# Folding the two key squares of an attention unit into one, from query block five on

## What was changed

From query block five on (index 4), except the block that begins a sequence pair (index 9), a unit is folded: after the scores DVE copies, under a mask, one square's valid triangle over the other's invalid one, and bias, exponential and division work on one square of 128 keys per head. PE turns two squares instead of four. ACT copies 256 columns, and DVE then makes from them a second copy that keeps only the part below the diagonal (`keep_below`). Since the first product of the weighing now runs over the whole folded square with the own block's values v(n), and the second over the kept part with the block before, v(n-1) is replaced by v(n-1) - v(n) once per block (`values_less`). The weighing moves from the start of a slot to behind the slot's first product, and waits for both new steps.

```diff
+FOLD = 4
+def folded(n):
+    return n >= FOLD and n % SEQ != 0
...
                 def copy_t(i):
...
+                    if folded(i // HP):
+                        act.activation(pT[:, i % HP, 0:2 * P], t_of(i)[:, 0:2 * P], ACT.Copy).then_inc(t_copied, 1)
+                        return
...
                 def add_bias(i):
...
+                    if folded(i // HP):
+                        own = i // HP % SEQ % 2 * P
+                        both = s_of(i)[:].rearrange("p (s c) -> p s c", s=2)
+                        above = before[:].bitcast(U16).rearrange("p (s c) -> p s c", s=1).broadcast_to([P, 2, P])
+                        dve.copy_predicated(both[:, :, own:own + P], above, both[:, :, P - own:2 * P - own]
+                                            ).then_inc(selected, 1)
...
+                        dve.wait_ge(selected, folded_before(i // HP) * HP + hp + 1)
+                        for s in range(2):
+                            done = dve.tensor_tensor_reduce(
+                                out=x_sc[:, i % XS, s, 0:P], in0=both[:, s, own:own + P],
+                                in1=nbias[:, 2 * hp + s, 2 * P:3 * P], scale=-SCALE, scalar=3.0e38,
+                                op0=ALU.add, op1=ALU.min, accum_out=least[:, hp, s:s + 1])
+                        done.then_inc(biased, 1)
+                        return
...
                 def normalise(i):
-                    keys, hp = keys_of(i // HP)[0], i % HP
+                    keys, hp = width_of(i // HP), i % HP
...
+                def keep_below(i):
+                    hp = i % HP
+                    dve.wait_ge(t_copied, i + 1)
+                    both = pT[:, hp, :].rearrange("p (m s c) -> p m s c", m=2, s=2)
+                    dve.tensor_tensor(both[:, 1], both[:, 0],
+                                      low_half[:].rearrange("p (s c) -> p s c", s=1).broadcast_to([P, 2, P]), ALU.mult
+                                      ).then_inc(masked, 1)
+
+                def values_less(n):
+                    dve.wait_ge(v_in[n % VS], (n // VS + 1) * 16)
+                    dve.wait_ge(pv_done, n)
+                    dve.tensor_tensor(v_sb[:, (n - 1) % VS, :], v_sb[:, (n - 1) % VS, :], v_sb[:, n % VS, :],
+                                      ALU.subtract).then_inc(v_less, 1)
+
+                def unfold(i):
+                    if i - TURN - 1 < UNITS and folded((i - TURN - 1) // HP):
+                        keep_below(i - TURN - 1)
+                    if i % HP == 0 and folded(i // HP - 1):
+                        values_less(i // HP - 1)
...
                         if i is not None and i < UNITS:
                             add_bias(i)
+                        if i is not None:
+                            unfold(i)
...
+                        if t == 0 and c == 1:
+                            dve.tensor_tensor(nbias[:, :, 2 * P:3 * P], nbias[:, :, P:2 * P], nbias[:, :, 0:P],
+                                              ALU.max).then_inc(bias_folded, 1)
...
                     for s in range(2):
-                        for j in range(keys_of(i // HP)[0] // P):
-                            at_ = (2 * s + j) * P
+                        for j in range(width_of(i // HP) // P):
+                            at_ = s * P if folded(i // HP) else (2 * s + j) * P
                             done = pe.transpose(t_of(i)[:, at_:at_ + P], x_sc[:, i % XS, s, j * P:(j + 1) * P],
                                                 ident[:])
...
+                    if folded(n):
+                        pe.wait_ge(masked, folded_before(n) * HP + HP)
+                        pe.wait_ge(v_less, folded_before(n) + 1)
+                        for hp in range(HP):
+                            for j, b in enumerate((n, n - 1)):
+                                for s in range(2):
+                                    done = pe.matmul(o_bank[s * D:(s + 1) * D, hp * P:(hp + 1) * P],
+                                                     v_sb[:, b % VS, hp * P + s * D:hp * P + (s + 1) * D],
+                                                     pT[:, hp, (2 * j + s) * P:(2 * j + s + 1) * P],
+                                                     start=(j == 0), stop=(j == 1))
+                        done.then_inc(pv_done, 1)
+                        return
...
                 def mlp_slot(t, c, i):
                     if i is not None:
-                        if t >= 1 and c == 4:
-                            pe.wait_ge(x2T_ready, t * BLK1)
-                        if t >= 1 and c == 9:
-                            pe.wait_ge(mask_ready, t)
-                        if t >= 1 and c == 14:
-                            pe.wait_ge(placed, t)
-                        before_mlp(i)
+                        if i < UNITS:
+                            scores(i)
...
                         first_product((ring_a(0, c), ring_a(1, c)), (x_hi[t % 2], x_lo[t % 2]), TOK1,
                                       h_bank[c % 2]).then_inc(h_ready, 1)
                     if i is not None:
+                        if t >= 1 and c == 4:
+                            pe.wait_ge(x2T_ready, t * BLK1)
+                        if t >= 1 and c == 9:
+                            pe.wait_ge(mask_ready, t)
+                        if t >= 1 and c == 14:
+                            pe.wait_ge(placed, t)
+                        weigh_in_slot(i)
                         after_mlp(i)
```

More of the change, by code:

```diff
@@ L8 @@
 F32, F32R, BF16 = mybir.dt.float32, mybir.dt.float32r, mybir.dt.bfloat16
-I32, U32 = mybir.dt.int32, mybir.dt.uint32
+I32, U32, U16 = mybir.dt.int32, mybir.dt.uint32, mybir.dt.uint16
 ALU = mybir.AluOpType
@@ L104, in keys_of, with width_of, folded_before @@
     return 2 * P, (0 if i % 2 else P), ((n - 1, n) if i % 2 else (n, n - 1))
+def folded(n):
+    return n >= FOLD and n % SEQ != 0
+def width_of(n):
+    return P if folded(n) else keys_of(n)[0]
+def folded_before(n):
+    return sum(folded(m) for m in range(n))
 def build(nc, a, out):
@@ L135, in build @@
         before_f = sb("before_f", [P, P], F32)
+        low_half = sb("low_half", [P, P], F32)
         iota_e = sb("iota_e", [P, BLK1, E], F32)
@@ L252, in build @@
         s_ready = sem("s_ready")
+        selected = sem("selected")
         biased = sem("biased")
+        bias_folded = sem("bias_folded")
+        masked = sem("masked")
+        v_less = sem("v_less")
         exp_done = sem("exp_done")
@@ L326, in build @@
         STEPS = 22
-        CONSTS = 11
+        CONSTS = 12
         WHOLE_AB = T1 * C1
@@ L403, in _ @@
                 consts = ((sb_scale, "scale_bias"), (w_route, "w_route"), (pick, "pick"), (noise, "noise"),
-                                 (before_f, "before"), (iota_e, "iota_e"), (region, "region"),
+                                 (before_f, "before"), (low_half, "low_half"), (iota_e, "iota_e"), (region, "region"),
                                  (iota_g, "iota_g"), (edge, "edge"), (token, "token"),
@@ L858, in add_bias @@
                         dve.wait_ge(nbias_cast, 2 * hp + 2)
+                    if folded(i // HP):
[4 more added lines that the diff above has]
+                                            ).then_inc(selected, 1)
+                        if i == FOLD * HP:
+                            dve.wait_ge(bias_folded, 1)
+                        dve.wait_ge(selected, folded_before(i // HP) * HP + hp + 1)
[6 more added lines that the diff above has]
+                        return
                     for s in range(2):
@@ L1308, in weigh_values, with weigh_in_slot @@
                     done.then_inc(pv_done, 1)
-                def before_mlp(i):
-                    if i >= WEIGH and (i - WEIGH) % HP == 0 and i > LEAD + 1:
+                def weigh_in_slot(i):
+                    if (i - WEIGH) % HP == 0 and i > LEAD + 1:
                         weigh_values((i - WEIGH) // HP)
-                    if i < UNITS:
-                        scores(i)
                 def after_mlp(i):
@@ L1594, in constants @@
         "before": np.triu(np.ones((P, P), np.float32), 1),
+        "low_half": np.tril(np.ones((P, P), np.float32), -1),
         "iota_e": np.broadcast_to(experts, (P, BLK1, E)).copy(),
```

## The computation

```python
scores = scale * np.matmul(q, k.transpose(0, 1, 3, 2))        # 4 x 8 heads, 576 tokens, head size 64
bias = slopes[:, None, None] * (-np.abs(rel))[None, :, :]     # rel = query position - key position
mask = (rel >= 0) & (rel < 128)
scores = np.where(mask, scores + bias[None], -1000000000.0)
scores = scores - np.max(scores, axis=-1, keepdims=True)
attn = np.exp(scores)
attn = attn / (np.sum(attn, axis=-1, keepdims=True) + 1e-09)
out = np.matmul(attn, v)
```

## Baseline

| | before |
|---|---|
| time, median of 3 runs | 1060.98 us (1060.34 to 1061.49) |
| profiled execution, its own time | 1061.32 us |
| its span in the trace | 1059.5 us |
| mean granted TensorE clock | 0.995 |
| PE busy | 1037.1 us (98%) |
| DVE busy | 657.4 us (62%) |
| ACT busy | 483.2 us (46%) |
| PE busy between 280 and 360 us | 79.48 of 80 us |
| DVE busy between 280 and 360 us | 58.82 of 80 us |

### Its profile

How to read it: one execution, slowest core, us unless ns; L and a number is a source line. 1 busy time by engine, 2 the same in 40 slices (tenths; PEclk the granted TensorE clock), 3 DMA queues, 4 the chain that set the end, 5 groups by cost and what they waited for, 6 DMA issues and landing times.

```text
span 1059.5 us, 18148 instructions
## 1 busy us (share of the span) xinstructions
PE 1037.1 (98%) x5837; PEld 900.2 (85%) x5838; DVE 657.4 (62%) x1955; ACT 483.2 (46%) x994; POOL 118.0 (11%) x122
## 2 busy tenths in 40 slices
PE   8799999999999999999999999999999999999997
PEld 4588888898888888889888888888879889889896
DVE  6888767776877776764657755545545435536422
ACT  6776656665556555544445232333323323233211
POOL 0000000200010020020021011211121111111211
PEclk8999999999999999999999999999999999999999
DMA  6666754655554242232364524452423515324312
GB/s 183 173 190 200 242 166 140 186 170 171 169 172 125 85 154 86 71 101 79 120 229 162 177 71 154 130 171 77 160 97 107 187 64 187 127 70 136 113 50 100
DMA packets 76618, 147.08 MB, mean 139 GB/s; under 512 B 12029, under 2 KB 12797, under 8 KB 76417
## 3 DMA queue, kind: packets, MB, share of 16 engines
q1 hardware_dynamic: 67584, 125.95, 37.8%
q0 software_dynamic: 8960, 20.21, 5.4%
HBM read 125.13 MB, written 46.78 MB: 162 GB/s over the span
## 4 chain that ended last, share of the span: by engine, by line
PE 91%; DVE 4%; ACT 2%; issue 2%; DMA 1%; SPq 0%; DVEq 0%; POOL 0%; POOLq 0%; ACTq 0%
PE bank L1323 24%; PE bank L1325 23%; PE bank L1324 23%; PE bank L1484 8%; PE bank L1304 3%; PE bank L1291 2%; PE bank L1270 1%; PE bank L1492 1%; PE bank L1271 1%; PE bank L1418 1%; PE bank L1425 1%; DVE x_sc L860 1%; ACT x_sc L622 1%; DVE k_lo L848 1%; PE bank L1342 1%
## 5 line engine op out<-in xcount | busy, mean ns | idle before, releaser
L1323 PE MATMUL bank<-w_hi,g_hi 128*128 128x512 f32 x312 | 127.6, 409 | 1.4 <-DVE g_lo L1208 1.2
L1325 PE MATMUL bank<-w_hi,g_lo 128*128 128x512 f32 x312 | 122.7, 393 | 0.0
L1324 PE MATMUL bank<-w_lo,g_hi 128*128 128x512 f32 x312 | 122.0, 391 | 0.0
L680 ACT ACTIVATE relu<-bank 128x384 f32<-128x384 f32 x96 | 47.2, 491 | 151.5 <-PE bank L1325 151.5
L915 DVE SCALAR_TENSOR_TENSOR relu<-relu,sb_scale 128x384 f32<-128x384 f32 x96 | 59.2, 617 | 66.1 <-ACT relu L680 66.0
L544 POOL DMA_INDIRECT rows_scratch<-x,slot x36 | 39.3, 1090 | 501.3 <-DVE x L996 492.2
L781 ACT ACTIVATE g_hi<-bank 128x384 fp32r<-128x384 f32 x56 | 27.5, 491 | 141.6 <-PE bank L1325 141.6
L1175 DVE SCALAR_TENSOR_TENSOR g_lo<-bank,g_hi 128x384 fp32r<-128x384 f32 x56 | 31.2, 557 | 72.6 <-ACT g_hi L781 72.4
L622 ACT ACTIVATE x_sc<-x_sc,least 128x256 f32<-128x256 f32 (+1 forms) x144 | 69.9, 488 | 12.9 <-DVE least L860 12.6
L791 ACT ACTIVATE relu<-bank 128x512 f32<-128x512 f32 x34 | 20.3, 598 | 115.8 <-PE bank L1484 115.8
L909 DVE TENSOR_TENSOR w_now_lo<-stage_a,w_now_hi 128x1024 fp32r<-128x1024 f32 x48 | 58.7, 1224 | 19.1 <-ACT w_now_hi L674 18.8
(11 more groups left out here) (215 smaller groups left out, 2776.4 us busy)
## 6 DMA issues: line engine op xcount, KB each, us to landing
stage_a<-in_w_first SPq DMA_DIRECT2D x92, 256.0 KB, 3.0
stage_a<-in_w_second SPq DMA_DIRECT2D x92, 256.0 KB, 3.2
qk_raw<-in_qk SPq DMA_DIRECT2D x144, 128.0 KB, 2.7
y_scratch<-in_blank SPq DMA_DIRECT2D x13, 768.0 KB, 6.5
stage_b<-in_w_first SPq DMA_DIRECT2D x28, 256.0 KB, 3.0
stage_b<-in_w_second SPq DMA_DIRECT2D x28, 256.0 KB, 3.8
rows_scratch<-in_blank SPq DMA_DIRECT2D x8, 774.0 KB, 6.6
rows<-rows_scratch SPq DMA_DIRECT2D x8, 774.0 KB, 6.8
```

The costliest lines, as they stand in the source:

```text
L680: act.activation(relu[:, (t * C1 + c) % GR, :], h_bank[c % 2][:, 0:TOK1], ACT.Relu).then_inc(relu_ready, 1)
L1323: pe.matmul(psum, lh, rh, start=(first and n == 0), stop=False)
L1324: pe.matmul(psum, lh, rl, start=False, stop=False)
L1325: done = pe.matmul(psum, ll, rh, start=False, stop=(last and n == len(pairs) - 1))
```

## On the chip

The kernel needs nearly the same time, 0.4% more.

| | before | after |
|---|---|---|
| time, median | 1060.98 us (1060.28 to 1061.49, 5 runs) | 1065.13 us (1064.43 to 1065.63, 5 runs) |
| ratio to before, 95% interval | | 1.004 (1.0029 to 1.0051) |
| profiled span | 1059.5 us | 1063.3 us |
| PE busy | 1037.1 us | 1027.1 us |
| DVE busy | 657.4 us | 681.6 us |

A forecast was written before the change was run, and what follows sets the result against it. TensorE was taken as the bound, busy 79.48 of 80 us where the change acts. The terms summed to 1061 - 12 + 16 = 1065 us, put at 1063 because waits may relieve each other, range 1054 to 1069.

The forecast's parts named there:

- its freed time: TensorE, 52 folded units: each loses two transposes of 0.11 us, gained whole, 11 us.
- the waits ahead of the weighing: TensorE, before the weighing: short waits of 0.2 to 0.3 us go, gaining 1 us.
- VectorE's new passes: VectorE, per folded unit: masked copy and mask product of 256 columns, about 0.4 us apiece, less some 0.4 us saved.
- the subtraction: VectorE, once per block: the subtraction of values costs some 0.7 us.
- 1.5 us in slot 9: TensorE at the weighing, four tiles: ready at 271.0, masks at 272.6, a wait of 1.5 us.
- 2.0 in slot 14: TensorE at the weighing, four tiles: ready at 297.9, mask product at 299.9, a wait of 2.0 us.
- 2 us in the first: First tile, where VectorE has weights in every slot: TensorE waits perhaps 2 us.
- The gains: TensorE: 11 us from transposes and 1 us from short waits before the weighing, 12 us taken off.
- the losses: TensorE waiting for VectorE: four tiles of 3.5 us, 14, and perhaps 2 in the first, 16 us added.
- the sum of 1065: Whole kernel: 1061 - 12 + 16 = 1065 us, before allowing that one slot's wait may take some of the next's.
- The side named as the strongest against: Slots 9 and 14: shorter VectorE steps or less lateness, waits near 1 us, about 1056 us; faster given 0.34.

## Review

### Why the prediction was nearly right: missed sizes that cancelled

The forecast was 1063 us, slower by 2, with 1054 to 1069 as range; the measured time is 1065.13, slower by 4.15 (0.4%, interval 0.29 to 0.51%). The main cause of the outcome: behind a slot's first product TensorE waits for VectorE's mask product, 11.3 us in eight weighings, because in VectorE's in-order queue it stands behind the masked copy and the bias of a newer unit. With the mask product and the subtraction of values put ahead of these two and nothing else changed, five of the eight waits lost 0.83 to 0.91 us each, the other three were gone, and the kernel took 1056.55 us. In a kernel that leaves out the mask product and the wait for it, the slots with attention ended 15.5 us sooner than after the change, and 11.1 us sooner than before it.

- The prediction said that TensorE bounds these stages and that its freed time, two transposes of 0.11 us in 52 units, is gained whole. The price is right and the "whole" is not. With the fold but no mask product, 40 of the 52 slots were shorter by 0.20 to 0.28 us than in the kernel before with only the weighing moved behind the first product. But at the end of the attention slots 7.3 of the 11.4 us were left (476.58 against 483.88 us), since in other slots TensorE, now earlier, waited for VectorE: the waits listed between 55 and 480 us rose from 1.0 to 3.6 us. The other way round it is the same: two more transposes in each of the 52 units made the kernel before 7.9 us slower, not 11.4, and took 2.3 us out of the waits that it had.
- It said that the waits ahead of the weighing, which stood at the start of a slot, go, 1 us. This term was sized far too small: moving the weighing alone, nothing folded, took the kernel to 1056.71 us, 4.0 to 4.3 us faster. The trace before lists seven such waits with 2.2 us, not 1, and these seven places gained 3.1 us, as a wait costs TensorE more than is printed: one of 0.23 us held up the next start by 0.3.
- It said that VectorE's new passes cost 0.4 us each and the subtraction 0.7. Right: 0.421 us for the mask product, 0.425 for the masked copy, 0.684 for the subtraction. The Trainium skill, "VectorE: DVE Perf Modes", section "The TRN2 errata — SBUF-src ops pay a fixed extra latency per instruction", gives (N+151)/0.96 ns for an fp32 addition of two tensors. By that the mask product, which is a product of two such tensors, would be 424 ns at 256 columns, an estimate; the trace agrees within 1%. The halved bias, 288 ns where it had been 420, shows too that half the columns take far more than half the time.
- It said that TensorE waits 1.5 us in slot 9 and 2.0 in slot 14, in four tiles, and 2 us in the first: 16 us. The mechanism is the one in the trace. Slot 9 waited 1.71, 1.69, 1.19 and 0.80 us in the second to fifth tiles, 5.4 us where 6 had been said. Slot 14 waited for the mask product in two tiles only, 0.86 and 0.84 us where 8 us in four tiles had been said. That step failed, since one tile was taken for all: in the second tile the units of slots 12 to 14 belong to the block with index 9, which is not folded, and in the fifth all units are done by then, so that no masked copy stands ahead of the mask product. VectorE's lateness was felt a slot earlier instead, where TensorE waited 0.41, 0.78, 0.77 and 0.80 us for a weight chunk in the four tiles. The first tile made up for slot 14: 1.76 and 2.43 us instead of 2, and 1.6 us more at a lower clock, which followed the second of these (below). At the starts of tiles transposes waited up to 1.0 us for VectorE, which had not been foreseen. Together the waits listed between 55 and 480 us rose from 3.1 to 17.1 us, by 14.0.

Summed at the end of the attention slots: the place of the weighing -3.8, the fold without its mask product -7.3, the mask product and its waits +15.5, together +4.4 (487.68 to 492.05 us). The gains had been put at 12 and were 11, the losses at 16 and were 15.5. That these came out so near is luck: the place of the weighing gained about 3 us more than its term, other waits took back about 4 us of the transposes, and too much in slot 14 stood against too little in the first tile. "I say 1063" took 2 us off the sum of 1065 for waits that would relieve each other. There was no such saving in the total, and the plain sum was nearer.

The side named as the strongest against, waits near 1 us each and about 1056 us, is what the reordered kernel shows: five waits of 4.4 us, 1056.55 us. But this is also the time of the kernel with the weighing moved and nothing folded, 1056.71. Even in the better order the fold gains nothing that can be told from zero: waits for mask, bias and weights of 9 us take back most of what the transposes free. Whether another place for the mask product, or another engine, would free them was not tried.

### What to carry to other kernels

When work moves from the bounding engine to one with free time, don't ask how much time is free but where the new result stands in that engine's queue when it is asked for; put what a bounding engine waits for ahead of what it doesn't. When one change moves a step and adds another, measure the move alone: here it gave 4 us by itself, and the fold in its better order gave no more on top. Before multiplying a wait by the number of tiles, look at which tiles have the same work in those slots.

### What the runs showed of the hardware

A single wait of 2.43 us was followed by a lower TensorE clock. Windows of 2 us after the change (us; busy time and count of PE, PEld, DVE, ACT, POOL; granted clock; DMA share; GB/s):

```profile
120.00:122.00 2.00, 2.00 (x14) 1.96 (x13) 1.90 (x7) 2.00 (x7) 0.00 (x0) 1.00 0.85 269
122.00:124.00 2.00, 0.87 (x5) 0.55 (x4) 1.99 (x4) 1.24 (x3) 0.00 (x0) 1.00 0.11 38
124.00:126.00 2.00, 0.70 (x13) 0.73 (x15) 1.97 (x8) 0.88 (x4) 0.00 (x0) 1.00 0.66 210
126.00:128.00 2.00, 2.00 (x24) 1.79 (x20) 1.68 (x7) 0.00 (x0) 0.00 (x0) 0.54 1.36 487
128.00:130.00 2.00, 2.00 (x9) 1.59 (x8) 0.69 (x1) 1.50 (x3) 0.00 (x0) 0.60 0.56 156
130.00:132.00 2.00, 2.00 (x11) 1.78 (x10) 0.00 (x0) 0.00 (x0) 0.00 (x0) 1.00 1.32 420
```

The granted clock went from 1.00 (2.4 GHz) to means of 0.54 and 0.60, so the lower level of 1.2 GHz held for most of 4 us, in which TensorE was at work again. The weighing there took 2.89 us, those of the other folded blocks 1.97:

```profile
125.30 2.89 PE L1374 MATMUL bank<-pT,v_sb 128*64 128x128 f32 x32 [2.43 <-DVE pT L931]
```

From its start to the first product of the next slot 5.85 us passed, against 4.25 in the kernel without the mask product, where TensorE did not wait there:

```profile
131.15 0.33 PE L1400 MATMUL bank<-x_hi,w_now_hi 128*128 128x384 f32 x1
```

```profile
121.40 1.97 PE L1371 MATMUL bank<-pT,v_sb 128*64 128x128 f32 x32
...
125.65 0.34 PE L1397 MATMUL bank<-x_hi,w_now_hi 128*128 128x384 f32 x1
```

So about 1.6 us go to the low clock. The two levels are those that the Trainium skill names in "TensorE: Matmul & The Clock Gate", section "What's actually happening". The seven shorter waits at a weighing, up to 1.76 us, left the weighing at 1.97 us; with the mask product ahead of the bias the same weighing waited 1.52 us and the clock stayed at 1.00 between 120 and 130 us, where it had been 0.83.
